# Delta-rule attention before a mixture of experts: the heads of a pair side by side, features by half of the pairs

**Profile.** The page is one execution under the profiler, slowest core; times in us unless marked ns, Lnnn a source line. Parts: engine busy times, 40 slices in busy tenths (PEclk is TensorE's granted clock), DMA queues, the critical chain, the costliest instruction groups (busy, mean ns, idle before and its releaser), DMA issues.

```text
span 2244.0 us, 44424 instructions
## 1 busy us (share of the span) xinstructions
PE 2164.0 (96%) x18020; PEld 1801.8 (80%) x18020; DVE 673.8 (30%) x1240; ACT 513.1 (23%) x945; POOL 390.1 (17%) x343
## 2 busy tenths in 40 slices
PE   6888888999999999999999999999999999999998
PEld 4666777888888888888888888888888888888887
DVE  6767773422221222222122222222222222311111
ACT  3444443112111211211121121112112111422221
POOL 0000002001110411221041122104112110622221
PEclk8999888999999999999999999999999999999999
DMA  7223220000100200010020001002001101000001
GB/s 162 59 56 63 47 76 30 21 5 29 46 9 5 65 9 8 30 42 9 5 65 9 9 29 41 9 5 65 9 9 35 35 9 33 28 15 14 14 14 28
DMA packets 119139, 70.40 MB, mean 31 GB/s; under 512 B 81792, under 2 KB 111488, under 8 KB 119040
## 3 DMA queue, kind: packets, MB, share of 16 engines
q1 hardware_dynamic: 116128, 64.10, 10.9%
q10 hardware_dynamic: 2912, 4.82, 0.6%
HBM read 62.50 MB, written 6.39 MB: 31 GB/s over the span
## 4 chain that ended last, share of the span: by engine, by line
PE 83%; DVE 0%; issue 0%; ACT 0%; DVEq 0%; ACTq 0%
PE mbank L1250 35%; PE mbank L1264 35%; PE mbank L1412 9%; PE mbank L1427 4%; DVE x_lo L1228 0%; DVE h_lo L1133 0%; DVE stage L1390 0%; ACT x_lo L1121 0%; ACT weights L1081 0%; DVE scaled L1150 0%; DVE sums L1185 0%; DVEq L1149 0%; ACT h_hi L1076 0%; ACTq L1075 0%
## 5 line engine op out<-in xcount | busy, mean ns | idle before, releaser
L1250 PE MATMUL mbank<-x_hi,weights 128*128 x2304 | 711.6, 390 | 2.1 <-DVEq L1186 1.4
L1264 PE MATMUL mbank<-h_hi,weights 128*128 128x512 f32 x2304 | 709.2, 389 | 0.0
L1133 DVE SCALAR_TENSOR_TENSOR h_lo<-mbank,h_hi 128x512 fp32r<-128x512 f32 x384 | 265.4, 691 | 956.3 <-ACT h_hi L1076 956.0
L1076 ACT ACTIVATE h_hi<-mbank 128x512 fp32r<-128x512 f32 x384 | 229.7, 598 | 1247.0 <-PE mbank L1250 1247.0
L1250 PEld LDWEIGHTS mbank<-x_hi,weights 128*128 128x128 f32 x2304 | 433.6, 188 | 92.9 <-issue 1.5
L1264 PEld LDWEIGHTS mbank<-h_hi,weights 128*128 128x128 f32 x2304 | 432.5, 188 | 89.6
L1250 PE MATMUL mbank<-x_lo,weights 128*128 x1152 | 449.1, 390 | 0.0
L1264 PE MATMUL mbank<-h_lo,weights 128*128 128x512 f32 x1152 | 448.1, 389 | 0.0
L1040 POOL TENSOR_TENSOR acc<-acc,scaled 128x512 f32 (+1 forms) x126 | 159.3, 1294 | 1009.2 <-DVE scaled L1150 1009.2
L1250 PEld LDWEIGHTS mbank<-x_lo,weights 128*128 128x128 f32 x1152 | 217.0, 188 | 45.1
L1264 PEld LDWEIGHTS mbank<-h_lo,weights 128*128 128x128 f32 x1152 | 216.2, 188 | 45.1
(11 more groups left out here) (130 smaller groups left out, 1238.1 us busy)
## 6 DMA issues: line engine op xcount, KB each, us to landing
stage<-in_moe_w_dram SPq DMA_DIRECT2D x64, 192.0 KB, 3.8
p_wide<-p_rows SPq DMA_DIRECT2D x48, 256.0 KB, 3.3
stage<-in_moe_w_dram SPq DMA_DIRECT2D x168, 64.0 KB
k_rows<-in_k_dram SPq DMA_DIRECT2D x48, 96.0 KB, 3.2
q_rows<-in_q_dram SPq DMA_DIRECT2D x48, 96.0 KB, 3.0
v_raw<-in_v_dram SPq DMA_DIRECT2D x48, 96.0 KB, 3.1
out_dram<-stage SPq DMA_DIRECT2D x48, 96.0 KB, 2.1
v_sb<-in_moe_w_dram ACTq DMA_DIRECT2D x6, 512.0 KB, 4.5
```

Source lines behind the costliest of these rows:

```text
L1076: act.activation(h_hi[:, f % RING], banks[f % 2][:], ACT.Relu).then_inc(high_h, 1)
L1133: dve.scalar_tensor_tensor(h_lo[:, f % RING], banks[f % 2][:], 0.0, h_hi[:, f % RING].bitcast(F32), ALU.max, ALU.subtract).then_inc(low_h, 1)
L1250: mm = pe.matmul(banks[f % 2][:], w[:, k, f], x[:, tile], start=first, stop=(k == K - 1 and x is x_lo))
L1264: mm = pe.matmul(banks[2 + K * s + k][:], w[:, f, cols], h[:, f % RING], start=(f == 0 and w is w2_hi and h is h_hi), stop=(f == FC - 1 an ...
```

**Old kernel.**

| what | value |
|---|---|
| time, median of 3 runs | 2251.02 us (2250.16 to 2251.4) |
| profiled execution: its own time | 2245.82 us |
| profiled execution: span | 2244.0 us |
| mean granted TensorE clock | 0.977 |
| TensorE matmul busy | 2164.0 us (96%), 18020 instructions |
| VectorE busy | 673.8 us (30%) |
| ScalarE busy | 513.1 us (23%) |
| GpSimd busy | 390.1 us (17%) |
| first matmul of the expert part on the chain that ended last | 368.03 us |

**Reference program.**

```python
# batch 4, heads 8, seq 768, head_dim 48; all float32
k_n = k / (norm(k, axis=-1) + 1e-6)
for t in range(S):                       # the state is (B, H, 48, 48)
    y[:, :, t] = einsum('bhd,bhde->bhe', q[:, :, t], state)
    v_old = einsum('bhde,bhd->bhe', state, k_n[:, :, t])
    state = state + beta_t * einsum('bhd,bhe->bhde', k_n[:, :, t], v[:, :, t] - v_old)
x = y.transpose(0, 2, 1, 3).reshape(3072, 384)
logits = x @ w_gate                      # 8 experts
P = exp(logits - max), 8 Sinkhorn rounds
out = sum_e P[:, e] * (relu(x @ w1[e]) @ w2[e])
out = ((out @ v1) * (out @ v2)) @ v3 @ v_out
```

**Change tried.** The pairs' halves and the heads swap roles. In the tiles with tokens in the partitions, head h now always has half h; in the turned tiles, the features of the first half of the pairs lie in the lower partitions and those of the second half in the upper ones, for both heads. Rows of keys and queries are padded from 48 to 64 features with zeros, so that one full transpose turns two pairs. The order of the quadrants of the other products follows from that. The router's weights are kept as one operand with the high parts in columns 0 to 7 and the low parts in columns 8 to 15; the two sums are added when the logits are turned back. Semaphore thresholds follow.

```diff
-        def tokens(h, b):
-            return HEADS[h ^ b]
-        def feats(h):
-            return slice(HEADS[h].start, HEADS[h].start + D)
+        def feats(b):
+            return slice(HEADS[b].start, HEADS[b].start + D)
...
+            def load_rows(src, g, dst, loaded):
+                for c in range(GROUP):
+                    for h, head in enumerate(HEADS):
                         for b in range(QUADS):
-                            sp.dma_start(dst[tokens(h, b), c * PAIRS + b * QP:c * PAIRS + (b + 1) * QP],
-                                         src[h, g, c][:, b * QP:(b + 1) * QP]).then_inc(loaded, 16)
+                            sp.dma_start(dst[head, c, :, b, 0:D], src[h, g, c][:, b * QP:(b + 1) * QP]).then_inc(loaded, 16)
...
+            for rows in (k_rows[0], q_rows, k_rows[1], k_rows[2]):
+                pool.memset(rows[:].rearrange("q c j b d -> q (c j b) d")[:, :, D:], 0.0).then_inc(pads_zero, 1)
...
             def turn(kind, g, c, src):
-                out = [bank(kind, g, QUADS * c + b) for b in range(QUADS)]
-                for i in range(QP):
-                    for b in range(QUADS):
-                        for h in range(2):
-                            rows = tokens(h, b)
-                            mm = pe.matmul(out[b][feats(h), i * CHUNK:(i + 1) * CHUNK], src[rows, c * PAIRS + b * QP + i],
-                                           ident[rows, rows], start=True, stop=True)
-                        if i == QP - 1:
-                            mm.then_inc(made, 1)
+                for n in range(QUADS):
+                    out = bank(kind, g, QUADS * c + n)
+                    for i in range(QP // 2):
+                        both = src[:, c, n * (QP // 2) + i].rearrange("q b d -> q (b d)")
+                        mm = pe.transpose(out[:, i * 128:(i + 1) * 128], both, ident[:])
+                    mm.then_inc(made, 1)
...
             def logits(g):
...
-                    for w, x in ((gate_hi, x_hi), (gate_lo, x_hi), (gate_hi, x_lo)):
-                        mm = pe.matmul(out[:], w[:, k], x[:, g, k], ...)
+                    for x in (x_hi, x_lo):
+                        mm = pe.matmul(out[:], gate[:, k], x[:, g, k], ...)
...
             def back(g):
...
-                    mm = pe.transpose(out[:, u * E:(u + 1) * E], logit_t[:, u * 128:(u + 1) * 128], ident[0:E, 0:E])
+                    mm = pe.matmul(out[:, u * E:(u + 1) * E], logit_t[:, u * 128:(u + 1) * 128], both_parts[:], start=True, stop=True)
...
             def residual(g, c, par):
...
-                            mm = product(banks[b][tokens(h, b)], j, k_turned[par][feats(h), c * PAIRS + b * QP + j],
-                                         state[feats(h), b, j])
+                            mm = product(banks[b][HEADS[h]], j, k_turned[par][feats(b), turned(c, j, h)], state[feats(b), h, j])
...
             def read_state(g, c):
...
-                for b in reversed(range(QUADS)):
-                    for j in range(QP):
+                for j in range(QP):
+                    for b in range(QUADS):
                         for h in range(2):
-                            mm = product(y_bank[b][HEADS[h]], j, q_turned[feats(h), c * PAIRS + b * QP + j], state[feats(h), b, j],
+                            mm = product(y_bank[b][HEADS[h]], j, q_turned[feats(b), turned(c, j, h)], state[feats(b), h, j],
                                          start=(j == 0), stop=False)
...
             def read_delta(g, c):
...
-                            mm = product(y_bank[b][HEADS[h]], j, gates[tokens(h, b), c * PAIRS + b * QP + j], delta[tokens(h, b), b, j],
+                            mm = product(y_bank[b][HEADS[h]], j, gates[HEADS[h], c * PAIRS + b * QP + j], delta[HEADS[h], b, j],
                                          start=False, stop=(j == QP - 1))
...
             def grow(g, c):
...
-                            mm = product(banks[b][feats(h)], j, k_rows[g % AHEAD][tokens(h, b), c * PAIRS + b * QP + j],
-                                         delta[tokens(h, b), b, j])
+                            mm = product(banks[h][feats(b)], j, k_rows[g % AHEAD][HEADS[h], c, j, b, 0:D],
+                                         delta[HEADS[h], b, j])
```

More of the change, by code:

```diff
@@ L92, in reuse @@
             return nc.alloc_sbuf_tensor_at(name, [128, *shape], F32, offset=at)
[L94 to L98, removed]
+        ROWS = (GROUP, QP, QUADS, HALF)
+        k_rows1, k_turned0, q_rows = reuse("k_rows1", *ROWS), reuse("k_turned0", SLOTS, CHUNK), reuse("q_rows", *ROWS)
+        k_rows0, gram0, l_prob, d_prob = (
+            reuse("k_rows0", *ROWS), reuse("gram0", SLOTS, CHUNK), reuse("l_prob", BLK, BLK), reuse("d_prob", BLK, BLK))
+        k_rows = [k_rows0, k_rows1, sb("k_rows2", [128, *ROWS])]
         k_turned = [k_turned0, sb("k_turned1", [128, SLOTS, CHUNK])]
         gram = [gram0, sb("gram1", [128, SLOTS, CHUNK])]
-        v_raw = [v_raw0, sb("v_raw1", [128, SLOTS, D])]
+        v_raw = [sb(f"v_raw{i}", [128, SLOTS, D]) for i in range(2)]
         ident = sb("ident", [128, 128])
-        later = sb("later", [128, 128])
         earlier = sb("earlier", [128, CHUNK])
@@ L119, in attention @@
         gate_raw = sb("gate_raw", [128, K, E])
-        gate_hi = sb("gate_hi", [128, K, 128], F32R)
-        gate_lo = sb("gate_lo", [128, K, 128], F32R)
-        logit_t = sb("logit_t", [E, T])
+        gate = sb("gate", [128, K, 128], F32R)
+        both_parts = sb("both_parts", [2 * E, E])
+        logit_t = gd[0:2 * E].rearrange("q s t -> q (s t)")[:, 0:T]
         delta = sb("delta", [128, QUADS, QP, D])
@@ L139, in attention @@
         PIECES = [(0, slice(k * F, (k + 1) * F)) for k in range(K)] + [(1, slice(i * 2 * DM, (i + 1) * 2 * DM)) for i in range(4)]
+        pads_zero = sem("pads_zero")
         consts_zero, consts, earlier_ready = sem("consts_zero"), sem("consts"), sem("earlier_ready")
@@ L245, in load @@
                 for c in range(GROUP):
-                    for h in range(2):
+                    for h, head in enumerate(HEADS):
+                        sp.dma_start(dst[head, c * PAIRS:(c + 1) * PAIRS], src[h, g, c]).then_inc(loaded, 16)
+            def load_rows(src, g, dst, loaded):
+                for c in range(GROUP):
+                    for h, head in enumerate(HEADS):
                         for b in range(QUADS):
-                            sp.dma_start(dst[tokens(h, b), c * PAIRS + b * QP:c * PAIRS + (b + 1) * QP],
-                                         src[h, g, c][:, b * QP:(b + 1) * QP]).then_inc(loaded, 16)
+                            sp.dma_start(dst[head, c, :, b, 0:D], src[h, g, c][:, b * QP:(b + 1) * QP]).then_inc(loaded, 16)
             def load_k(g):
-                load(k_in, g, k_rows[g % AHEAD], k_loaded[g % AHEAD])
+                load_rows(k_in, g, k_rows[g % AHEAD], k_loaded[g % AHEAD])
             def body(g, par, nxt, nxt2):
@@ L272, in body @@
                     sp.wait_ge(made, after("qt", g + 1, TURN - 1))
-                    load(q_in, g + 2, q_rows, q_loaded)
+                    load_rows(q_in, g + 2, q_rows, q_loaded)
             load_k(0)
-            load(q_in, 0, q_rows, q_loaded)
+            load_rows(q_in, 0, q_rows, q_loaded)
             sp.dma_start(v3_sb[:, 0], v3_in[0]).then_inc(v3_loaded[0], 16)
@@ L282, in _ @@
             sp.wait_ge(made, after("qt", 0, TURN - 1))
-            load(q_in, 1, q_rows, q_loaded)
+            load_rows(q_in, 1, q_rows, q_loaded)
             load_k(2)
@@ L297, in split_w @@
                                    ).then_inc(w_low, 1)
+            for rows in (k_rows[0], q_rows, k_rows[1], k_rows[2]):
+                pool.memset(rows[:].rearrange("q c j b d -> q (c j b) d")[:, :, D:], 0.0).then_inc(pads_zero, 1)
             pool.memset(ident[:], 0.0).then_inc(consts_zero, 1)
-            pool.memset(later[:], 1.0).then_inc(consts_zero, 1)
+            pool.memset(earlier[:], 1.0).then_inc(consts_zero, 1)
             pool.wait_ge(consts_zero, 2)
@@ L303, in _ @@
                                pattern=[[-1, 128]], channel_multiplier=1).then_inc(consts, 1)
-            pool.affine_select(out=later[:], in_=later[:], compare_op=ALU.is_gt, fill=0.0, base=0,
-                               pattern=[[1, 128]], channel_multiplier=-1).then_inc(consts, 1)
-            pool.wait_ge(consts, 2)
+            pool.wait_ge(consts, 1)
             for h, head in enumerate(HEADS):
-                pool.tensor_copy(earlier[head], later[head, head]).then_inc(earlier_ready, 1)
+                pool.affine_select(out=earlier[head], in_=earlier[head], compare_op=ALU.is_gt, fill=0.0, base=0,
+                                   pattern=[[1, CHUNK]], channel_multiplier=-1).then_inc(earlier_ready, 1)
                 pool.wait_ge(earlier_ready, h + 1)
@@ L352, in take_logits @@
                 act.wait_ge(made, after("logits", g))
-                act.copy(logit_t[:], bank_of("logits", g)[0:E, :]).then_inc(copied, 1)
```

(55 more changed lines are left out.)

**Outcome.** Run time went down by 0.84%.

The kernel took 2230.07 us, the median of five runs (2225.27 to 2238.38), against 2251.02 us of the kernel before beside it (2249.52 to 2251.4). The medians lie 20.95 us apart. The ratio, taken over all runs and not from the medians, is 0.9916 with a 95% interval of 0.9892 to 0.994, which is 13.5 to 24.3 us faster. The profiled execution took 2229.91 us, 15.9 less than the profiled one of before, which at 2245.82 us was itself 5.2 under its median. The traces therefore show 15.9 of the 21 us.

What follows compares the result with a forecast made beforehand. TensorE was taken to bound the attention part (41.58 of 49 us a body). Matmul savings of 0.5 to 1.2 us plus perhaps 1 made 1.5 to 2 a body, 9 to 12 in six, counted as 8: 2243 us, range 2233 to 2252.

Steps and rivals of the forecast that it cites:

- the turns: Attention bodies: 64 small instructions (1.07 us) become eight full transposes (about 1.25 us); four cost 0.7 us a body.
- the wait for instructions: Attention bodies: 16% fewer matmul instructions shorten TensorE's idle time, some of 7.4 us, by perhaps 1 us a body.
- The array-time terms: TensorE's time in each attention body: four changes to its matmul work, summing to only 0.5 to 1.2 us gained.
- the state read: Attention bodies: reading the state gets four quadrants per bank instead of two diagonal ones; two reads save 2.2 us a body.
- the delta read: Attention bodies: reading the delta falls back to the diagonal, 1.35 to about 2.2 us; two cost 1.7 us a body.
- The router: Attention bodies: three fewer of its nine matmuls save 0.7 us, about twice that where the clock is low.
- VectorE's chain: Attention part: VectorE's work from inverse to inverse takes part of the 9 to 12 us gain, leaving 8.
- The feared other side: Chain to next residual: longer delta reading costs twelve times 0.85 us, quicker state reading fills idle time: 2259 us; slower 0.17.

**Why the prediction was wrong.**

The forecast was 2243 us, 8 us faster, in a range of 2233 to 2252. The kernel took 2230.07 us, 21 us faster. The direction was right and the size was not.

With the turns alone replaced in the old kernel, it became 16.8 us faster (ratio 0.9929, interval 0.9909 to 0.995); with the turns alone put back in the new one, the gain was gone and the kernel stood 0.19% above the old one (interval 0.05% to 0.33%). In the attention part of the traces, idle time of TensorE that nothing in the profile explains fell from 41.6 to 27.9 us, while its busy time stayed at 295 us. Nearly all of that idle time (40.5 of 41.6 us before) sits every 127.2 matmuls in the instruction stream, and each such wait ends 1.2 to 1.7 us after a 16.3 kB packet of instructions has landed. When 64 matmuls were put ahead, 25.6 of 26.6 us stayed at those counts, with other operations standing there.

**The step that failed is the size of the wait for instructions.** The prediction named it, saw 16% fewer matmuls a body, and gave "perhaps 1 us more" a body, 6 in all, as if the waits shrank with the number of instructions. They fell by 13.7 us, a third, for 14% fewer matmuls; 10.1 us of that lie behind the start, where they count. The waits follow fast blocks, not blocks: 42 of 75 stretches of 127.2 matmuls ran in under 3 us before, 22 of 64 after. Turns were among the fastest users of instructions, 64 matmuls in 1.1 us. The traces show 15.9 of the 21 us, as the traced run of the old kernel was itself 5.2 us under its median.

**The array-time terms came out near the forecast, but their sum does not show in TensorE's busy time.** Over the six bodies and the start, from each group's start to the next one's, idle time taken out: the state read saved 11.4 us (forecast 13.2) and the delta read cost 9.4 (10.2), both as foreseen. The router saved 7.0 us in its matmuls (forecast 4 to 8), but adding its two sums by full-precision matmuls instead of transposes cost 3.6, which was left out. The turns were forecast to cost 4 and saved 2.3. That makes a saving of 7.7 us, where 3 to 7 were forecast, and yet TensorE's busy time was 295.5 us before and 295.2 after: operations that the change doesn't touch took longer, in a stretch whose mean granted clock was 0.85 instead of 0.87. With the same matmuls, a turn's transposes only alternating between two banks, one execution had a mean clock of 0.87 and a busy time of 287.8 us, 7.7 less than before; but its attention part ended no earlier (353.33 against 353.72 us), as waiting for one load at the start rose from 1.2 to 7.6 us. Why the clock differs isn't shown.

**VectorE's chain was said to take part of the gain.** It did a little: TensorE's idle time released by VectorE went from 12.4 to 13.2 us.

**The feared other side was outweighed by the turns.** The longer delta read was to cost 0.85 us twelve times while the quicker state read went for nothing, which gave 2259 us; 10.2 us on top of 2251 are 2261, and the prediction doesn't say where the other 2 come from. Something of it may have come: the rest of the change, without the turns, made the old kernel 5.0 us slower. But that kernel's mean clock was lower as well (0.84 instead of 0.87), so the reason isn't shown. Put back to two quadrants at a time, the state read cost 3.4 us by the medians, within the spread, while in the one trace the attention part ended 11.8 us later; what it is worth stays open.

**What to carry to other kernels.**

Idle time that a profile puts down to nothing should be laid against the count of instructions and against the packets of the instruction queue. Here it recurred at a fixed spacing whatever operation stood there, just behind a packet's landing: the engine waited for its instructions. Then fewer, larger instructions for the same array time pay, above all in stretches where small ones run fastest. Here eight transposes and 64 small matmuls took the same 1.1 us, and the difference was worth 17 us in the old kernel and the whole gain, 21 us, in the new one. A wait that is removed ahead of a load that lands no earlier only becomes a wait for that load.

**What was not expected of the hardware.**

- Waits at every 127.2 matmuls (with as many weight loads, 254.4 instructions) came to 40.5 us of the attention part's 368 before, up to 5.8 us at once, in code without a loop. Each ended 1.2 to 1.7 us after an instruction packet had landed, and packets started at least 3.27 us apart.
- Eight full 128 by 128 transposes took 1.09 us at a granted clock of 1.00, no longer than the 64 quadrant matmuls that they replace (1.07 us).
- The timed runs of the changed kernel spread over 13 us (2225.27 us at a mean granted clock of 0.979, 2238.38 at 0.970), those of the old one beside it over 1.9 us. Beside the experiments, eleven runs of the old one spread over 8.2 us.
